# First network's matmuls read their moving operand from the last token to the first

## The diff under test

Every matmul of m = 0 reads its 512 moving columns with a step of -1, so that column j of the result is token 511 - j. The first product thus leaves the tokens in reversed order in `h_ps`, `hidden`, `g_hi` and `g_lo`; the second product reads those reversed again, which puts the tokens in `acc_a` and `acc_b` in their first order. For m = 1 the slices are those of before. Weights, results, waits and the order of the instructions are as before. The matmuls of the convolution keep their direction.

```diff
--- before.py
+++ after.py
@@ -743,6 +743,13 @@
             def columns(g, c):
                 return slice((g * CPG + c) * P, (g * CPG + c + 1) * P)
 
+            def part_columns(m, c):
+                if m == 1:
+                    return slice(c * TOK, (c + 1) * TOK)
+                return slice((c + 1) * TOK - 1, c * TOK - 1 if c else None, -1)
+
+            TOKENS = (slice(None, None, -1), slice(None))
+
             def bank(g, c):
                 return h_ps[g % 2][:, c * TOK:(c + 1) * TOK]
 
@@ -750,14 +757,14 @@
 
                 w = (win_hi_a, win_lo_a, win_hi_a)[term][m]
                 x = (in_hi_a, in_hi_a, in_lo_a)[term][src]
-                return nc.tensor.matmul(bank(g, c), w[HALVES[r], columns(g, c)], x[HALVES[r], :],
+                return nc.tensor.matmul(bank(g, c), w[HALVES[r], columns(g, c)], x[HALVES[r], TOKENS[m]],
                                         start=start, stop=c == 0 and r == 1 and term == 2)
 
             def in_rest(m, g, src, term, r, start=False, stop=False):
 
                 w = (win_hi_b, win_lo_b, win_hi_b)[term][m]
                 x = (in_hi_b, in_hi_b, in_lo_b)[term][src]
-                return nc.tensor.matmul(bank(g, r), w[HALVES[r], columns(g, r)], x[HALVES[r], :],
+                return nc.tensor.matmul(bank(g, r), w[HALVES[r], columns(g, r)], x[HALVES[r], TOKENS[m]],
                                         start=start, stop=stop)
 
             def out_a_part(m, g, acc, c, term, r):
@@ -765,7 +772,7 @@
                 w = (wout_hi_a, wout_lo_a, wout_hi_a)[term][m]
                 x = (g_hi, g_hi, g_lo)[term]
                 return nc.tensor.matmul(acc_a[acc][:, :], w[HALVES[r], g * CPG + c, :],
-                                        x[HALVES[r], g % PARTS, c * TOK:(c + 1) * TOK],
+                                        x[HALVES[r], g % PARTS, part_columns(m, c)],
                                         start=g == 0 and c == 0 and term == 0 and r == 1,
                                         stop=g == GROUPS - 1 and c == 1 and term == 2 and r == 0)
 
@@ -785,7 +792,7 @@
                         split(pe, g // 2, 0)
                     if n == 2 and g == 0:
                         pe.wait_ge(in1_ready, 2)
-                    mm = nc.tensor.matmul(bank(g, c), w[0][:, columns(g, c)], x[1][:, :],
+                    mm = nc.tensor.matmul(bank(g, c), w[0][:, columns(g, c)], x[1][:, TOKENS[0]],
                                           start=start and n == 0, stop=stop and n == 2)
                 return mm
 
```

## The program it belongs to

```python
x = attn(x, weight)                      # (2, 4096, 192) -> (8192, 192)
h = x @ w_in1                            # first network, (8192, 2048)
x = (h * clip(h + 3, 0, 6) / 6) @ w_out1
h = x @ w_in2                            # second network
out = where(h > 0, h, exp(min(h, 0)) - 1) @ w_out2
```

## The kernel as it stood

| | before |
|---|---|
| time, median of 3 runs | 1118.96 us (1118.76 to 1119.24) |
| span of the profiled execution | 1117.4 us |
| TensorE matmuls, busy | 1112.0 us (100%), 9732 matmuls |
| TensorE weight loads, busy | 1014.9 us (91%) |
| VectorE busy | 899.8 us (81%) |
| ScalarE busy | 633.1 us (57%) |
| GpSimd busy | 40.4 us (4%) |
| mean granted TensorE clock | 1.000 |

### Its profile

The page is one execution under the profiler, slowest core; times in us unless marked ns, Lnnn a source line. Parts: engine busy times, 40 slices in busy tenths (PEclk is TensorE's granted clock), DMA queues, the critical chain, the costliest instruction groups (busy, mean ns, idle before and its releaser), DMA issues.

```text
span 1117.4 us, 24067 instructions
## 1 busy us (share of the span) xinstructions
PE 1112.0 (100%) x9732; PEld 1014.9 (91%) x9732; DVE 899.8 (81%) x966; ACT 633.1 (57%) x688; POOL 40.4 (4%) x39
## 2 busy tenths in 40 slices
PE   9999999999999999999999999999999999999998
PEld 8999999999999999999999999999999999999997
DVE  8897888878888787887878878788787887876776
ACT  7765655555555555555555555465555655546544
POOL 5332000000000000000000000000000000000000
PEclk9999999999999999999999999999999999999999
DMA  4310010100101001010010100001000010000000
GB/s 179 108 55 1 1 34 0 33 0 0 33 0 33 0 0 33 0 33 0 0 33 0 33 0 4 29 0 33 0 27 6 0 33 0 10 5 11 6 2 29
DMA packets 10664, 22.48 MB, mean 20 GB/s; under 512 B 1424, under 2 KB 1424, under 8 KB 10640
## 3 DMA queue, kind: packets, MB, share of 16 engines
q1 hardware_dynamic: 10496, 22.12, 6.0%
q10 hardware_dynamic: 144, 0.01, 0.0%
HBM read 15.83 MB, written 6.29 MB: 20 GB/s over the span
## 4 chain that ended last, share of the span: by engine, by line
PE 99%; DMA 0%; ACT 0%; issue 0%; DVE 0%
PE h_ps L753 31%; PE acc_a L767 31%; PE acc_b L775 21%; PE h_ps L760 16%; PE h_ps L788 0%; PE h_ps L929 0%; DMA taps<-tap_w 0%; PE acc_a L929 0%; PE acc_a L848 0%; PE acc_a L822 0%; PE acc_b L830 0%; PE acc_b L842 0%; PE acc_a L823 0%; PE acc_b L824 0%; PE acc_a L829 0%; ACT out_a L477 0%
## 5 line engine op out<-in xcount | busy, mean ns | idle before, releaser
L358 ACT CAST g_hi<-hidden 128x1024 fp32r<-128x1024 f32 x254 | 267.3, 1052 | 351.0 <-DVE hidden L589 238.0
L610 DVE TENSOR_TENSOR g_lo<-hidden,g_hi 128x1024 fp32r<-128x1024 f32 x254 | 310.8, 1224 | 126.5 <-ACT g_hi L358 126.4
L753 PE MATMUL h_ps<-in_hi_a,win_hi_a 64*128 64x512 f32 x1012 | 390.8, 386 | 0.0
L767 PE MATMUL acc_a<-g_hi,wout_hi_a 64*128 64x512 f32 x1012 | 390.8, 386 | 0.0
L767 PE MATMUL acc_a<-g_hi,wout_lo_a 64*128 64x512 f32 x1012 | 390.8, 386 | 0.0
L753 PE MATMUL h_ps<-in_hi_a,win_lo_a 64*128 64x512 f32 x1012 | 390.8, 386 | 0.0
L753 PE MATMUL h_ps<-in_lo_a,win_hi_a 64*128 64x512 f32 x1012 | 390.7, 386 | 0.0
L775 PE MATMUL acc_b<-g_hi,wout_b 64*128 64x512 f32 x1012 | 350.4, 386 | 0.0
L767 PE MATMUL acc_a<-g_lo,wout_hi_a 64*128 64x512 f32 x1012 | 310.1, 386 | 0.0
L775 PE MATMUL acc_b<-g_lo,wout_b 64*128 64x512 f32 x1012 | 310.1, 386 | 0.0
L584 DVE SCALAR_TENSOR_TENSOR hidden<-hidden,h_ps 128x1024 f32<-128x1024 f32 x126 | 153.8, 1221 | 59.9 <-ACT hidden L348 59.7
(11 more groups left out here) (119 smaller groups left out, 1216.7 us busy)
## 6 DMA issues: line engine op xcount, KB each, us to landing
xwin_a<-x_win SPq DMA_DIRECT2D x16, 259.0 KB, 2.7
raw_in<-w_in SPq DMA_DIRECT2D x8, 512.0 KB, 3.7
out_t<-out_a SPq DMA_DIRECT2D x16, 256.0 KB, 2.9
xwin_b<-x_win SPq DMA_DIRECT2D x15, 259.0 KB, 3.0
raw_out<-w_out SPq DMA_DIRECT2D x8, 384.0 KB, 3.6
out_t<-out_b SPq DMA_DIRECT2D x16, 128.0 KB, 2.3
xnext_b<-x_win SPq DMA_DIRECT2D x1, 259.0 KB, 4.2
taps<-tap_w ACTq DMA_DIRECT2D x1, 7.0 KB, 2.7
```

The lines of the kernel that those rows point to most:

```text
L358: nc.scalar.copy(g_hi[:, g % PARTS, :], hidden[:, g % 2, :]).then_inc(hi_ready, 1)
L610: nc.vector.tensor_tensor(g_lo[:, g % PARTS, :], hidden[:, g % 2, :], g_hi[:, g % PARTS, :].bitcast(F32), ALU.subtract).then_inc(lo_ready, 1)
L753: return nc.tensor.matmul(bank(g, c), w[HALVES[r], columns(g, c)], x[HALVES[r], :], start=start, stop=c == 0 and r == 1 and term == 2)
L767: return nc.tensor.matmul(acc_a[acc][:, :], w[HALVES[r], g * CPG + c, :], x[HALVES[r], g % PARTS, c * TOK:(c + 1) * TOK], start=g == 0 and ...
```

## Forecast, written ahead of the run

TensorE was taken to bound the kernel from end to end, 9732 matmuls at 114 ns making 1112.0 us of the span. With differences summing to zero it forecast 1119.0 us, range 1117.5 to 1145.

## Measured

New time over old: 1.0163, so slower.

The kernel after takes 1137.54 us (median of 4 runs, 1137.15 to 1138.12), the kernel before 1119.1 us in the same session. The ratio is 1.0163, with a 95% interval of 1.0149 to 1.0177: slower by 18.4 us, or 1.6%. The interval excludes a ratio of 1, so the loss is real, though it is smaller than 2%.

The account below looks back on a forecast made before the run.

Parts of the forecast that it names:

- the likeliest case: Reversed moving reads: TensorE still streams one column in 0.44 ns, other traffic is unchanged, differences sum to zero; same, chance 0.60.
- a rival of a guessed size: Start of each of the 2432 reversed pairs: 10 ns more, giving about 1143 us; chance of slower 0.34.
- TensorE is the bound, and the time is matmuls times interval: Whole kernel: TensorE is busy 1112.0 us, which over 9732 matmuls is 114 ns each.
- The change adds no instruction and no wait: Whole kernel: the change adds no instruction, moves no wait and changes no size, only the address step in 4864 matmuls.
- TensorE streams one column in the same 0.44 ns at a step of -1: 4864 reversed matmuls, 556 us of TensorE: the same contiguous words, so 512 columns still take about 225 ns.
- the sum of differences of zero: Whole kernel: streaming, the array's other half, weight loads, ScalarE and VectorE all stay as before, so nothing is added or saved.
- The way to the other side: Moving reads: the read path fetches ahead only upwards, so reversed matmuls slow down, to 1675 or 1143 us; slower, chance 0.34.
- half the rate: Every reversed matmul streams at half the rate, the 556 us double and the kernel ends near 1675 us.
- The weight load lies inside the interval and is not touched: Each matmul interval of one half, 0.22 to 0.23 us: the 0.18 us weight load lies inside it, unchanged.

## Afterwards

### Why the prediction was right and where it was wrong

The range, 1117.5 to 1145 us, held the measured 1137.54 us, a loss of 1.6%. But the mechanism of the likeliest case, matmuls of unchanged length and 1119.0 us, did not come: the forecast missed by 18.5 us. The range held by luck, as it went up to 1145 us only for a rival of a guessed size, 10 ns for each pair of reversed matmuls, where 6.7 ns were measured.

**TensorE is the bound, and the time is matmuls times interval.** Right. After the change TensorE's busy time grew by 19.0 us, from 1112.0 to 1131.0 us, and the span by 18.9 us, with a longest wait of 1.2 us before and after.

**The change adds no instruction and no wait.** Right. 24067 instructions before and after, and the granted clock is 1.00 in both, so the clock pays for none of it.

**TensorE streams one column in the same 0.44 ns at a step of -1, because that visits the same contiguous words.** This step failed, and with it the sum of differences of zero. A matmul with 512 columns read downwards takes 233.3 ns, one read upwards 226.7 ns. The kernel works in groups of 38 matmuls, 19 for each half of the array. These groups hold 83 x 38 + 42 x 18 + 45 x 20 = 4810 downward matmuls, half of them in each half of the array; 2405 x 6.67 ns is 16.0 us. In the 87 groups in which upward and downward reads mix, the changes of direction take another 20 ns each, which is 1.7 us. Together that is about 17.8 us of the 18.4 us measured, and the reversed matmuls outside the groups add some 0.2 us. The rest is not explained by single reads: the two profiled executions, 18.9 us apart, also differ by 0.9 us ahead of the first group, and a kernel with the same reads there (both networks downwards) differed by only 0.1 us.

**The main cause is the falling order in which the 16-byte pieces of the moving operand are read.** With the pieces of 4 words falling and the words inside them rising, in the first network, the kernel took 1137.84 us, the whole loss; with the pieces rising and the words inside falling it took 1119.36 us, none of it. With both networks read downwards it took 1151.42 us, and every group of 38 matmuls took 4433 ns where the kernel before takes 4307 ns. Other engines have no part: in a stretch of matmuls alone, behind the kernel's end, the intervals were 226.7 and 233.3 ns as in the middle of it. The number of weight columns has no part in the time of the downward read: 233.3 ns with 128 and with 8.

**The way to the other side.** The prediction named two sizes for a read path that fetches ahead only upwards: half the rate (1675 us) and 10 ns more at the start of each of 2432 reversed pairs (1143 us). The first is excluded by the 233.3 ns. The second was near in size, 3 ns too large for each pair, but its mechanism is not shown. A fixed price at the start of a read is not what the runs have: in stretches of matmuls alone, downward less upward was 6.7 ns at 512 columns, 2.7 at 480, 4.0 at 448 and 2.8 at 416 with 128 weight columns, and 1.7 ns at 512, 1.8 at 384 and nothing at 256 with 32 weight columns. Nor is it a price of each column.

**The weight load lies inside the interval and is not touched.** Incomplete. The load's place matters to the upward read: with the moving operand at column 0 and the weights at column 0 it takes 226.7 ns, with the weights moved by 8 columns 233.0 ns, and with both moved by 8 columns 226.7 ns again. By the sizes of its tiles the kernel before has all its weight and moving blocks at multiples of 256 bytes from one another, which is the fast case. The downward order has no fast case among 22 places of its block, moved by 4 to 512 columns. The Trainium skill, page "SBUF — State Buffer", section "A bandwidth-pool intuition that's wrong (but worth ruling out)", gives LDWEIGHTS a second independent read port beside that of the moving operand. The runs do not agree that the two are independent, as 8 columns between them cost 6 ns; the measurement decides.

**What stays open.** Why the downward order never reaches 226.7 ns is not shown. A meeting of the moving read with the load of the next weights fits the upward order, where their distance counts, but the downward read does not get shorter with 8 weight columns in place of 128, and the upward read is slower with 64 and 32 weight columns (229.7 and 231.7 ns) than with 128 and 8 (226.7 ns). A run without any weight load was not made, nor one with the order of the weights turned round. Which form such a meeting would have is left open too.

### What to carry to other kernels

When a row of matmuls back to back is the bound, treat the address pattern of the moving operand as part of its price even at step 1 or -1: 3% of each fp32r matmul with 512 columns hung on it here. Let the 16-byte pieces (4 words of 4 bytes) rise; if an order has to be turned round, turn the words inside the pieces or let another engine do it, if that has time to spare (not tried here). Keep the moving blocks and the weights at multiples of 256 bytes from one another (seen in stretches of matmuls alone; no whole kernel was run at another distance), and check the interval between two starts in the trace against the same shape elsewhere: 226.7 against 233.3 ns cannot be seen in the share of busy time, which is 100% in both.

### What the runs showed of the hardware that was not expected

- Turning the words inside a 16-byte piece is free (1119.36 us against 1119.32 us, and 231.7 ns in a stretch of matmuls alone with 32 weight columns, as at step 1), while turning the order of the pieces costs. The Trainium skill, page "Advanced Engine Details and Errata", section "SBUF Cachelines", has lines of 16 bytes, with full performance as long as accesses stay in one line and at least two of them hit it. That the word order inside a piece is free agrees with it.
- Step 2 takes 455.7 ns and step -2 466.6 ns for 512 columns, against 231.7 and 233.3 ns at steps 1 and -1. Two words of each line are read at step 2, so by that section it would run at full speed; here it runs at half, and the measurement decides.
- The upward read depends on its distance from the weights: 226.7 ns at distances of 0, 60 and the multiples of 64 columns that were tried (at 64 itself after some matmuls), up to 234.7 ns elsewhere. Moving every tile by 32 bytes changes nothing (1119.36 us).
- Changing the direction from one matmul to the next costs more than either direction alone: 235.9 ns in turns, against 231.7 ns up and 233.3 ns down with 32 weight columns. In the kernel after, the two intervals behind a change take 238 and 232 ns upwards and 240 and 231 ns downwards.
- Two directions at the same time cost nothing: with one half of the array read upwards and the other downwards, each half keeps its own 226.7 or 233.3 ns.
